# One use of the misc bank per tile, earlier turning of q and k, and output copies behind the next exponential

**Trace summary.** The page is one execution under the profiler, slowest core; times in us unless marked ns, Lnnn a source line. Parts: engine busy times, 40 slices in busy tenths (PEclk is TensorE's granted clock), DMA queues, the critical chain, the costliest instruction groups (busy, mean ns, idle before and its releaser), DMA issues.

```text
span 955.5 us, 17295 instructions
## 1 busy us (share of the span) xinstructions
PE 891.5 (93%) x5783; PEld 757.4 (79%) x5783; DVE 585.3 (61%) x929; ACT 485.4 (51%) x842; POOL 149.0 (16%) x162
## 2 busy tenths in 40 slices
PE   4999999999999519999999999999995999999998
PEld 4876676776766319998999989998894999999997
DVE  4687777767777576766767666576666423323322
ACT  4676767677766325746557565574656111111111
POOL 2222232222221011102011020110102111011000
PEclk9999999999999759999999999999998999999999
DMA  5112112111100057977869778796784121021000
GB/s 114 26 29 64 42 25 62 25 45 41 41 25 17 17 196 256 374 234 248 284 222 297 230 248 279 231 304 212 245 328 153 35 66 44 22 66 44 22 23 23
DMA packets 119661, 125.62 MB, mean 131 GB/s; under 512 B 45520, under 2 KB 90704, under 8 KB 119632
## 3 DMA queue, kind: packets, MB, share of 16 engines
q1 hardware_dynamic: 112944, 102.69, 34.3%
q0 software_dynamic: 6688, 22.55, 7.2%
HBM read 110.80 MB, written 14.42 MB: 131 GB/s over the span
## 4 chain that ended last, share of the span: by engine, by line
PE 82%; DVE 10%; issue 4%; ACT 3%; DMA 1%; SPq 0%; POOL 0%; DVEq 0%; ACTq 0%; POOLq 0%
PE ps L834 19%; PE ps L836 19%; PE ps L835 19%; PE ps L751 6%; PE ps L781 4%; PE ps L741 3%; PE ps L706 3%; PE ps L717 2%; PE ps L743 2%; DVE negmax L1317 2%; PE ps L827 2%; PE ps L703 1%; DVE q_hl L1260 1%; DVE ffn_w_lo L1484 1%; ACT k_top L1014 1%
## 5 line engine op out<-in xcount | busy, mean ns | idle before, releaser
L1465 DVE TENSOR_TENSOR w_lo<-raw,w_hi 128x1024 fp32r<-128x1024 f32 x152 | 182.7, 1224 | 71.5 <-ACT w_hi L1095 70.9
L1095 ACT CAST w_hi<-raw 128x1024 fp32r<-128x1024 f32 x152 | 156.2, 1052 | 49.7 <-PE ps L836 49.7
L834 PE MATMUL ps<-xT_hi,ffn_w_hi 128*128 128x256 f32 x432 | 123.0, 285 | 3.5 <-DVEq L1596 3.5
L835 PE MATMUL ps<-xT_lo,ffn_w_hi 128*128 128x256 f32 x432 | 122.9, 285 | 0.0
L836 PE MATMUL ps<-xT_hi,ffn_w_lo 128*128 128x256 f32 x432 | 122.9, 284 | 0.0
L834 PE MATMUL ps<-xT_hi,w_hi 128*128 128x256 f32 x384 | 109.6, 285 | 2.4 <-DVE xT_lo L1473 1.9
L1317 DVE TENSOR_REDUCE negmax<-ps 128x1 f32<-128x768 f32 x96 | 91.7, 955 | 32.4 <-PE ps L743 31.9
L835 PE MATMUL ps<-xT_lo,w_hi 128*128 128x256 f32 x384 | 109.3, 285 | 0.0
L836 PE MATMUL ps<-xT_hi,w_lo 128*128 128x256 f32 x384 | 109.3, 285 | 0.0
L834 PE MATMUL ps<-w_hi,hT_hi 128*128 128x512 f32 x248 | 98.3, 396 | 0.0
L836 PE MATMUL ps<-w_hi,hT_lo 128*128 128x512 f32 x248 | 96.7, 390 | 0.0
(11 more groups left out here) (196 smaller groups left out, 1652.9 us busy)
## 6 DMA issues: line engine op xcount, KB each, us to landing
raw<-in_moe_w SPq DMA_DIRECT2D x152, 512.0 KB, 4.3
expert_out<-y_sb POOLq DMA_DIRECT2D x12, 512.0 KB, 3.6
f_raw<-in_ffn_w SPq DMA_DIRECT2D x3, 1536.0 KB, 14.0
qk<-in_q SPq DMA_DIRECT2D x16, 192.0 KB, 2.8
qk<-in_k SPq DMA_DIRECT2D x16, 192.0 KB, 3.2
vals<-in_v SPq DMA_DIRECT2D x16, 192.0 KB, 3.3
x<-x_pair SPq DMA_DIRECT2D x8, 384.0 KB, 3.0
out<-y_sb SPq DMA_DIRECT2D x6, 512.0 KB, 2.8
```

The lines of the kernel that those rows point to most:

```text
L834: pe.matmul(dst, a_hi, b_hi, start=first, stop=False)
L835: pe.matmul(dst, a_hi, b_lo, start=False, stop=False)
L1095: act.copy(w_part(0, c), raw[:, c, :]).then_inc(s_split_a, 1)
L1465: dve.tensor_tensor(w_part(1, c), raw[:, c, :], w_part(0, c).bitcast(F32), ALU.subtract).then_inc(s_split_d, 1)
```

**Timings so far.**

| what | value |
|---|---|
| median of three executions | 954.8 us (954.67 to 956.81) |
| the profiled execution's own time | 957.29 us |
| its span | 955.5 us |
| TensorE matmul busy | 891.5 us, 93% |
| VectorE busy | 585.3 us, 61% |
| ScalarE busy | 485.4 us, 51% |
| chain of waits, by engine | PE 82%, DVE 10%, issue 4%, ACT 3% |

**Computes.**

```python
q_assign = argmax(einsum('bhsd,hcd->bhsc', q_n, c_n))   # 16 clusters per head
k_assign = argmax(einsum('bhsd,hcd->bhsc', k_n, c_n))
mask = q_assign[:, :, :, None] == k_assign[:, :, None, :]
scores = where(mask, scale * (q @ k.T), -1e9)
attn = softmax(scores)
x = attn @ v
...
logits = x @ w_gate          # the gate reads the attention's output
```

**Modification.** The uses of the misc bank are spread over the tiles, mostly one for each, and nearly all stand before the turning of the probabilities. T1A and T1B of a head come one to two tiles earlier, so that one more use stands ahead of the first tile. The two TURNs of a head stand in different tiles, and each waits for its own half of the output. ScalarE copies a finished output after the next tile's exponential, no longer before it. The marks of the clusters are made after the copy of the turned probabilities, as before, but in a tile whose CL is the first use. At the end one of the last two TURNs goes ahead of the last value matmuls.

```diff
-        PROLOGUE = HEADUSES + 1
+        PROLOGUE = HEADUSES + 2
...
-            return ((this_head(T1B), this_head(CL)),
-                    (None, None),
-                    (this_head(OHA), this_head(OHB)),
-                    (None, None),
-                    (turn_last(0), turn_last(1)),
-                    (next_head(T1A), None),
-                    (next_head(T1B), next_head(CL)),
-                    (None, None),
-                    (next_head(OHA), next_head(OHB)),
-                    (None, None),
-                    (turn(0), turn(1)),
-                    (head_after(T1A), None))[i]
+            return ((this_head(CL), None),
+                    (turn_last(0), None),
+                    (this_head(OHA), None),
+                    (this_head(OHB), None),
+                    (next_head(T1A), turn_last(1)),
+                    (next_head(T1B), None),
+                    (next_head(CL), None),
+                    (turn(0), None),
+                    (next_head(OHA), None),
+                    (next_head(OHB), None),
+                    (head_after(T1A), turn(1)),
+                    (head_after(T1B), None))[i]
...
-        SECOND_HEAD = tuple((1, 1, w, 0, HEADUSES + w) for w in (T1A,))
+        SECOND_HEAD = tuple((1, 1, w, 0, HEADUSES + w) for w in (T1A, T1B))
...
-            return around(u, QT * (1 - h))[0][0][-1]
+            return around(u, QT * (1 - h))[0][0][-1] - 1
...
-            return around(u, QT * (1 - h) + 2)[1][0][-1]
+            return around(u, QT * (1 - h) + 3)[0][0][-1]
...
-                        pe.wait_ge(s_outT, 2 * head + 2 + 1)
+                        pe.wait_ge(s_outT, 2 * head + n + 1 + 1)
...
             loop_pairs(pe, pair)
+            misc_use(LAST_TURN[:1])
             for part in range(3):
                 half_outputs(PAIRS - 1, 3, part)
-            misc_use(LAST_TURN)
+            misc_use(LAST_TURN[1:])
...
                     if more_scores(u, i + 1):
                         softmax_exp(u, i + 1)
+                    if i in (2 * HT, 3 * HT):
+                        copy_outputs(u, i // HT - 2)
+                    elif i in (0, HT) and (not isinstance(u, int) or u):
+                        copy_outputs(u - 1, i // HT + 2)
                     misc_copy(m1)
...
-                    if i % HT == HT - 1:
-                        if i >= HT:
-                            copy_outputs(u, i // HT - 1)
-                        elif not isinstance(u, int) or u:
-                            copy_outputs(u - 1, 3)
 
             loop_pairs(act, pair)
+            copy_outputs(PAIRS - 1, 2)
             copy_outputs(PAIRS - 1, 3)
...
-                    if m2 and m2[0][2] == CL:
-                        mark_clusters(*m2[0][:2])
+                    if m1 and m1[0][2] == CL:
+                        mark_clusters(*m1[0][:2])
```

More of the change, by code:

```diff
@@ L506, in next_pair @@
                 load_v(0, 2 * u + 2)
-                sp.wait_ge(s_mfull, PROLOGUE + 4 if first else USES * u + (PROLOGUE + FIRST_USES - USES + 4))
+                sp.wait_ge(s_mfull, PROLOGUE + 3 if first else USES * u + (PROLOGUE + FIRST_USES - USES + 4))
                 load_qk(1, 2 * u + 3)
```

**Effect.** The edit hardly moved the run time (+0.43%).

The changed kernel takes 960.08 us (median of nine executions, 959.66 to 961.51); the kernel before, run beside it, took 956.69 us. The ratio is 1.0043 with a 95% interval of 1.0031 to 1.0054: slower by 3.4 us between the medians, about 4 us by the ratio.

What follows compares the result with a forecast made beforehand. TensorE was taken to bound attention, at 18.74 us per head with about 0.5 us waiting. Gaining 0.3 to 0.4 us per head (5 to 6 us in all) and under 1 us at the end gave 949 us, likely 942 to 957.

Steps and rivals of the forecast that it cites:

- TensorE sets the pace: Attention: TensorE's period per head is 18.74 us; work without waits 18.2 to 18.3 us, so about 0.5 us waits.
- The change adds no arithmetic and only moves waits: Whole change: no arithmetic is added or removed, only waits move; what follows attention is unchanged and starts earlier.
- 0.3 to 0.4 us back per head: Attention tiles: with one misc use per tile, copies have most of a tile to finish; 5 to 6 us in all.
- Under 1 us gained at the end of the attention: End of attention: the first last-turn runs before the remaining value matmuls, estimated gain under 1 us.
- The strongest way to the other side: VectorE fuller in two tiles, ScalarE's second one-hot copies late: 0.4 us more per head, near 961 us; slower: 0.18.
- The output copy behind the next exponential: ScalarE: the exponential no longer stands behind the output copy, before which ScalarE idles 0.51 us; part of the per-head gain.

**Why the prediction was wrong.**

Main cause of the measured outcome: the new order lets VectorE's marks of the clusters fall into the time in which GpSimd doubles q, one mark takes 1.02 us in place of 0.26, and together with the low part of q, which GpSimd's doubling of k draws out from 0.95 to 1.57 us, this makes VectorE late for a row maximum that the exponential, the output copy and the next head's scores wait for; TensorE's period per head rose from 18.77 to 18.95 us. With one wait added, so that GpSimd doubles q after the marks, both instructions were short again and the changed kernel took 948.1 us in place of 960.1, 0.991 of the kernel before.

- TensorE sets the pace, a head without waits takes 18.2 to 18.3 us and so about 0.5 us of a head is waiting: right for the kernel before. The gaps in TensorE's row there add up to 0.44 us per head (0.87 us over two heads, 119.21 to 156.78 us), which leaves 18.33 of 18.77 us.
- The change adds no arithmetic and only moves waits: wrong. It moved instructions of one engine onto those of another. The instructions are the same, but VectorE's busy time rose from 585.3 to 597.7 us. The prediction took durations from the old trace and carried them into an order in which other engines run beside them. TensorE's own work changed too: the cluster product takes 1.26 us in the changed kernel, 1.47 in the kernel before.
- 0.3 to 0.4 us back per head, from more time for the copies out of the bank: this is the step that failed. The period rose by 0.18 us, since VectorE came late. With GpSimd's doubling of q put behind the marks the period did fall, from 18.77 in the kernel before to 18.13 us, and the chain of waits named TensorE alone. Of these 0.64 us, 0.44 are the old gaps, all gone; the other 0.2 us is time in which TensorE was not idle, of which the shorter cluster product is one part. So the new order can bring what was forecast and more, but only where GpSimd does not hold VectorE up. Which of its moves brings that was not separated.
- Under 1 us gained at the end of the attention, where a turned output goes ahead of the last value matmuls: right, 0.77 us.
- The strongest way to the other side was named rightly, VectorE full in the tiles after the cluster picking and ScalarE's one-hot copies late for the next head's scores, with 961 us against 960.1 measured. It also named the marking and the low part of q, but as work that fills VectorE and not as instructions that GpSimd draws out. Taking out the scaling, named beside them, did not help: with the two turned outputs moved out of those tiles together with their scalings the kernel took 963.8 us and the value matmuls still waited 0.46 us per head. With only the doubling of k moved behind the low part of q, so that 0.61 us of VectorE's time was saved, it took 950.2 us and the period fell by 0.60 us. This way was given a chance of 0.18. More could be read from the old trace: VectorE runs there almost without a pause from the cluster product to the row maximum behind the low part of q (139.51 to 145.31 us), the doublings on GpSimd stand beside it, and the low part of q takes 1.45 us there, already drawn out. That 961 came so near to 960.1 is in part luck: the loss of 0.4 us per head, some 6 us in all, was assumed and is about twice the measured one (0.18 us per head, 3.4 us in all), and the kernel before took 956.7 us beside the changed one and not the 954.8 us that the forecast started from.
- The output copy behind the next exponential was counted as a gain. With VectorE late it is a loss: with the copy put back ahead of the exponential, and nothing else changed, the kernel took 955.5 us, some 5 us less than the changed kernel (0.9987 against 1.0043 of the kernel before). Whether it is a gain where VectorE is on time no run shows.
- The same wait for the marks, added to the kernel before, changed nothing for the better (957.7 us, 1.0013 of the kernel before), though the low part of q fell from 1.46 to 1.00 us there as well. There the value matmuls still waited for the output copy, 2.7 us over 13 heads: the old order is held by ScalarE's copies, the new one by VectorE. That is how a change can remove one limit and show the next.

**What to carry to other kernels.**

When an order of work is changed, look up for each moved instruction what the other engines do at its new place; VectorE and GpSimd instructions on SBUF can draw one another out (here 0.26 to 1.02 us, 1.46 to 2.15 us), and a duration of the old trace doesn't hold there. An instruction that is held shows as a longer one and not as a wait, so compare the duration of the same line in both traces. Let the instruction that somebody waits for begin first, and put the other behind it with a wait: here that cost nothing and was worth about 12 us (0.991 against 1.0043 of the kernel before). Moving work out of VectorE's full tile did not help here, where TensorE's share of that work left the tile with it: the wait stayed at 0.46 us.

**What the runs showed of the hardware.**

An instruction of VectorE with two inputs in SBUF and one of GpSimd on SBUF did not share the time: the one that began second was held. The mark of 0.26 us took 1.02 us when it began 0.56 us into a doubling; the doubling kept its 1.46 us. The other way round, the doubling of k took 2.15 us when the low part of q had begun 0.13 us ahead of it, and the low part of q kept its 0.95 us. With the two kept apart (doubling of k behind the low part of q) they took 1.46 and 0.95 us. Row maxima, which read PSUM, took 0.94 to 0.96 us beside a doubling as well as alone.

The held instruction ended a little sooner than if it had begun only at the end of the other. The mark ended 0.12 us behind the doubling, where it needs 0.26 us alone; the low part of q of the changed kernel 0.82 us behind the doubling of k (127.78 against 126.96), where it needs 0.95; the drawn-out doubling of k 1.33 us behind the low part of q (123.76 against 122.43), where it needs 1.46. So 0.13 to 0.14 us of the held one did not have to wait in these three cases.

The Trainium skill, page "SBUF — State Buffer", section "SBUF: two separate sides", describes this as a pair of ports that a VectorE instruction with two inputs in SBUF and a GpSimd instruction that reads SBUF lock against each other: the one that "starts first gets the pair for the whole instruction; the other fully blocks". The three cases above agree with it in which of the two is held, and until when, but for the 0.13 to 0.14 us; that ports are the reason no run here shows.
